# Attention scores from 64-row products, one head on each half of the partitions

### Which function is being tuned?

```python
# q, k, v: (B=4, H=8, S=576, DH=64) float32
scores = (q @ k^T) / 8
rel    = i - j
scores = where((rel >= 0) & (rel < 128), scores - slope[h] * |rel|, -1e9)
attn   = softmax(scores)
x      = (attn @ v) as (B*S=2304, 512)
x      = moe(x)     # top 1 of 8 experts, 512 -> 1024 -> relu -> 512, times the gate
out    = moe2(x)    # all 4 experts, weighted by domain_probs
```

### What was edited?

q and k are laid out with the pair's first head on partitions 0 to 63 and its second on 64 to 127. A head's scores become three 64-row products (hi by hi, hi by lo, lo by hi), issued in turn for the two heads, each head into a PSUM bank of its own. Three banks go round for the scores (0, 1, 4) by head, where two had gone round by duo, and `pv` keeps one bank (5) where it had two. ScalarE casts the high parts of q and k of every pair, GpSimd makes both low parts in one instruction, and the fp32r copies by DMA are gone, as is every second copy on the partitions.

```diff
 BANKS = 2
+SCORE_BANKS = (0, 1, 4)
+PV_BANK = 5
...
         att = [slot0 + PART, extra]
-        qk_sb = place("qk_raw", [P, 2, 2, 2, S], F32, att)
-        qkh = place("qk_split", [P, 3, 2, 2, S], F32R, att)
-        kl = place("k_lo", [P, 2, 2, S], F32R, att)
+        qk_sb = place("qk_raw", [P, 2, 2, S], F32, att)
+        qkh = place("qk_hi", [P, 3, 2, S], F32R, att)
+        qkl = place("qk_lo", [P, 2, 2, S], F32R, att)
         v_sb = place("v", [P, 2, V_COLS], F32, att)
...
         WARM_SECOND = 5
-        PIECES = [(1, 0), (1, 1), (0, 0), (0, 1)]
-        SPLIT_AT = [PIECES[0:2], PIECES[2:4]]
+        CAST_AT = 3
+        FIRST_COLS = ((0, 2 * P), (2 * P, S))
         ZEROS_MADE = 7
...
         SHARE_AT = 18
-        ACT_CASTS = 11
         ALIBI_AT = 8
...
-        def raw_loads_of(n):
-            return 16 if n < 2 else 16 + n // 2 * 32
+        def score_bank(s):
+            return SCORE_BANKS[s % len(SCORE_BANKS)]
...
             def load_qk(p, k):
-                if p < 2:
-                    sp.dma_start(qk_sb[:, k].rearrange("p a h s -> p (a h s)"),
-                                 qk[:, bass.ds(p * (4 * S), 4 * S)]).then_inc(qk_in[k], 16)
-                else:
-                    sp.dma_start(qk_sb[:, k, 1].rearrange("p h s -> p (h s)"),
-                                 qk[:, bass.ds(p * (4 * S) + 2 * S, 2 * S)]).then_inc(qk_in[k], 16)
-                    sp.dma_start(qk_sb[0:DH, k, 0].rearrange("p h s -> p (h s)"),
-                                 qk[0:DH, bass.ds(p * (4 * S), 2 * S)]).then_inc(qk_in[k], 16)
+                sp.dma_start(qk_sb[:, k].rearrange("p a s -> p (a s)"),
+                             qk[:, bass.ds(p * (2 * S), 2 * S)]).then_inc(qk_in[k], 16)
...
-            def load_qk_hi(p):
-                parts = 1 if p >= ACT_CASTS else 2
-                pool.dma_start(qkh[:, hi_buffer(p), 0:parts].rearrange("p a h s -> p (a h s)"),
-                               qk[:, bass.ds(p * (4 * S), parts * 2 * S)]).then_inc(qk_hi[hi_buffer(p)], 16)
             def split_qk(p, k):
...
                 at = hi_buffer(p)
-                if p == 1:
-                    pool.wait_ge(second_hi, 2)
-                else:
+                if p > 1:
                     pool.wait_ge(scores_ready, (p - 1) * QT)
-                if p + 1 < NP:
-                    load_qk_hi(p + 1)
-                if p > 1:
-                    pool.wait_ge(qk_in[k], raw_loads_of(p))
-                    pool.wait_ge(qk_hi[at], (p + 1) // 3 * 16)
-                if p >= ACT_CASTS:
-                    pool.wait_ge(k_cast, 2 * (p - ACT_CASTS + 1))
-                g.tensor_tensor(kl[:, k], qk_sb[:, k, 1], qkh[:, at, 1].bitcast(F32),
-                                ALU.subtract).then_inc(k_split, 1)
-                pool.wait_ge(k_split, p)
-                if p == 1:
-                    pool.wait_ge(second_hi, 4)
-                g.tensor_tensor(qkh[0:DH, at, 0], qk_sb[0:DH, k, 0], qkh[0:DH, at, 0].bitcast(F32),
+                    pool.wait_ge(qk_in[k], (p // 2 + 1) * 16)
+                pool.wait_ge(hi_cast, 2 * p)
+                g.tensor_tensor(qkl[:, k].rearrange("p a s -> p (a s)"), qk_sb[:, k].rearrange("p a s -> p (a s)"),
+                                qkh[:, at].rearrange("p a s -> p (a s)").bitcast(F32),
                                 ALU.subtract).then_inc(qk_lo, 1)
-                pool.wait_ge(qk_lo, p + 1)
...
-            def cast(n, a_, h, done):
-                act.wait_ge(qk_in[n % 2], 16)
-                a.copy(qkh[:, hi_buffer(n), a_, h], qk_sb[:, n % 2, a_, h]).then_inc(done, 1)
-            cast(0, 0, 0, first_q)
-            cast(0, 0, 1, first_q)
-            for a_, h in SPLIT_AT[0]:
-                cast(1, a_, h, second_hi)
+            def cast(n, a_, cols, done):
+                act.wait_ge(qk_in[n % 2], (n // 2 + 1) * 16)
+                if n > 2:
+                    act.wait_ge(scores_ready, (n - 2) * QT)
+                a.copy(qkh[:, hi_buffer(n), a_, cols], qk_sb[:, n % 2, a_, cols]).then_inc(done, 1)
+            for first, end in FIRST_COLS:
+                cast(0, 0, slice(first, end), first_q)
+            cast(1, 1, slice(0, S), hi_cast)
...
                 if j == 0:
-                    for a_, h in SPLIT_AT[1]:
-                        cast(1, a_, h, second_hi)
+                    cast(1, 0, slice(0, S), hi_cast)
                 for b in batch_due(j, EXPS_AT):
...
                     a.activation(exp_l[:, :, 0:E1], shift_l[:], ACT.Exp).then_inc(exps, 1)
-                n = j // QT + 2
-                if j % QT >= QT - 2 and ACT_CASTS <= n < NP:
-                    act.wait_ge(scores_ready, (n - 2) * QT)
-                    act.wait_ge(qk_in[n % 2], raw_loads_of(n))
-                    h = j % QT - (QT - 2)
-                    a.copy(qkh[:, hi_buffer(n), 1, h], qk_sb[:, n % 2, 1, h]).then_inc(k_cast, 1)
+                n, at = j // QT + 2, j % QT - CAST_AT
+                if at in (0, 1) and n < NP:
+                    cast(n, 1 - at, slice(0, S), hi_cast)
                 if j == TURN_EARLY + 1:
...
-            def split_first(h, done):
+            def split_first(i, done):
                 dve.wait_ge(qk_in[0], 16)
-                at = hi_buffer(0)
-                v.tensor_copy(qkh[:, at, 1, h], qk_sb[:, 0, 1, h]).then_inc(first_k, 1)
-                dve.wait_ge(first_k, h + 1)
-                v.tensor_tensor(kl[:, 0, h], qk_sb[:, 0, 1, h], qkh[:, at, 1, h].bitcast(F32), ALU.subtract)
-                dve.wait_ge(first_q, h + 1)
-                v.tensor_tensor(qkh[0:DH, at, 0, h], qk_sb[0:DH, 0, 0, h], qkh[0:DH, at, 0, h].bitcast(F32),
+                at, cols = hi_buffer(0), slice(*FIRST_COLS[i])
+                v.tensor_copy(qkh[:, at, 1, cols], qk_sb[:, 0, 1, cols]).then_inc(first_k, 1)
+                dve.wait_ge(first_k, i + 1)
+                v.tensor_tensor(qkl[:, 0, 1, cols], qk_sb[:, 0, 1, cols], qkh[:, at, 1, cols].bitcast(F32), ALU.subtract)
+                dve.wait_ge(first_q, i + 1)
+                v.tensor_tensor(qkl[:, 0, 0, cols], qk_sb[:, 0, 0, cols], qkh[:, at, 0, cols].bitcast(F32),
                                 ALU.subtract).then_inc(done, 1)
...
                 v.tensor_tensor_reduce(out=sp_sb[0:m, slot, 0:w],
-                                       in0=ps[0:m, s // 2 % BANKS, s % 2 * 2 * P:s % 2 * 2 * P + w],
+                                       in0=ps[0:m, score_bank(s), 0:w],
                                        in1=bias[0:m, h % H, c0:c0 + w], scale=-SCALE, scalar=3.0e38,
...
                 dve.wait_ge(pv_done, j + 1)
-                v.tensor_copy(ot_sb[:, at, 0:m], ps[:, 4 + j % BANKS, 0:m]).then_inc(heads_copied, 1)
+                v.tensor_copy(ot_sb[:, at, 0:m], ps[:, PV_BANK, 0:m]).then_inc(heads_copied, 1)
...
                 m = ROWS[t]
-                pe.wait_ge(scores_masked, 2 * j + 2)
-                for hd in range(2):
-                    if j == 0 and hd == 0:
-                        pe.wait_ge(first_split, 1)
-                    elif t == 0:
-                        if n == 0:
-                            for i in range(WARM_SECOND):
-                                mm(ps[:, 4, 0:2 * P], ident[:], mask[:], start=True, stop=True)
-                        pe.wait_ge(qk_lo, n + 1)
-                    o = ps[0:m, j % BANKS, hd * 2 * P:hd * 2 * P + w]
-                    lhs = qkh[:, hi_buffer(n), 0, hd, t * P:t * P + m]
-                    mm(o, lhs, qkh[:, hi_buffer(n), 1, hd, first:first + w], start=True, stop=False)
-                    last = mm(o, lhs, kl[:, k, hd, first:first + w], start=False, stop=True)
+                pe.wait_ge(scores_masked, 2 * j + 2 * BANKS - 1)
+                if j == 0:
+                    pe.wait_ge(first_split, 1)
+                elif n > 0 and t == 0 or j == 2:
+                    pe.wait_ge(qk_lo, n + 1)
+                at = hi_buffer(n)
+                qh, kh, ql, kl = qkh[:, at, 0], qkh[:, at, 1], qkl[:, k, 0], qkl[:, k, 1]
+                for i, (q_, k_) in enumerate(((qh, kh), (qh, kl), (ql, kh))):
+                    for hd in range(2):
+                        last = mm(ps[0:m, score_bank(2 * j + hd), 0:w], q_[hd * DH:(hd + 1) * DH, t * P:t * P + m],
+                                  k_[hd * DH:(hd + 1) * DH, first:first + w], start=(i == 0), stop=(i == 2))
                 last.then_inc(scores_ready, 1)
...
                     pe.wait_ge(v_loaded[n % 2], (n // 2 + 1) * 16)
-                if j >= BANKS:
-                    pe.wait_ge(heads_copied, j - BANKS + 1)
+                if j > 0:
+                    pe.wait_ge(heads_copied, j)
                 blocks = key_blocks(t)
...
                         c0, v0 = hd * turned_width(t) + i * m, (kb * 2 + hd) * DH
-                        last = mm(ps[hd * DH:(hd + 1) * DH, 4 + j % BANKS, 0:m], v_sb[0:w, n % 2, v0:v0 + DH],
+                        last = mm(ps[hd * DH:(hd + 1) * DH, PV_BANK, 0:m], v_sb[0:w, n % 2, v0:v0 + DH],
```

(15 more changed lines are left out.)

### What does the profiler show before the change?

The page is one execution under the profiler, slowest core; times in us unless marked ns, Lnnn a source line. Parts: engine busy times, 40 slices in busy tenths (PEclk is TensorE's granted clock), DMA queues, the critical chain, the costliest instruction groups (busy, mean ns, idle before and its releaser), DMA issues.

```text
span 1192.5 us, 19315 instructions
## 1 busy us (share of the span) xinstructions
PE 1165.0 (98%) x6456; PEld 1019.9 (86%) x6457; DVE 703.8 (59%) x1589; ACT 436.6 (37%) x920; POOL 799.4 (67%) x541
## 2 busy tenths in 40 slices
PE   7999899999999999999999999999999999999996
PEld 6877777888878889999999999999999999999995
DVE  6777875222222266666666666666666666666664
ACT  6777741111211243333333333333333333333330
POOL 7568775666666766568668776587678676666662
PEclk9999999999999999999999999999999999999999
DMA  9998978788888521222212232122111221111111
GB/s 294 336 316 246 334 271 305 291 321 318 315 316 319 192 72 71 81 80 80 80 71 72 80 115 82 51 90 80 71 71 71 89 107 71 71 58 56 65 36 53
DMA packets 47853, 181.75 MB, mean 152 GB/s; under 512 B 10016, under 2 KB 16160, under 8 KB 32032
## 3 DMA queue, kind: packets, MB, share of 16 engines
q1 hardware_dynamic: 28880, 111.95, 26.9%
q0 software_dynamic: 9536, 56.64, 13.4%
q10 hardware_dynamic: 9360, 12.17, 2.9%
HBM read 161.45 MB, written 19.36 MB: 152 GB/s over the span
## 4 chain that ended last, share of the span: by engine, by line
PE 79%; DMA 7%; issue 5%; POOL 4%; DVE 2%; ACT 1%; POOLq 1%; SPq 0%; DVEq 0%; ACTq 0%
PE ps L1860 33%; PE ps L1803 29%; DMA w_raw<-weights 3%; PE ps L1717 3%; PE ps L1701 3%; PE ps L1630 3%; POOL w_split L647 3%; DMA w_split<-weights 3%; PE ps L1646 2%; PE ps L1614 2%; PE ps L1602 1%; DMA qk_raw<-q_k_turned 1%; PE ps L1603 1%; POOL k_lo L587 0%; PE ps L1756 0%
## 5 line engine op out<-in xcount | busy, mean ns | idle before, releaser
L1556 DVE SCALAR_TENSOR_TENSOR out_sums<-ps,share_token,out_sums 128x512 f32<-128x512 f32 x270 | 202.4, 750 | 130.7 <-PE ps L1860 129.4
L1803 PE MATMUL ps<-x_hi,w_hi 128*128 128x384 f32 x672 | 225.4, 335 | 1.2 <-DVE h_lo L1540 1.2
L1803 PE MATMUL ps<-x_lo,w_hi 128*128 128x384 f32 x672 | 225.4, 335 | 0.0
L1860 PE MATMUL ps<-w_hi,h_hi 128*128 128x512 f32 x576 | 225.4, 391 | 0.0
L1860 PE MATMUL ps<-w_hi,h_lo 128*128 128x512 f32 x576 | 225.1, 391 | 0.0
L1803 PE MATMUL ps<-x_hi,w_lo 128*128 128x384 f32 x672 | 225.1, 335 | 0.0
L1860 PE MATMUL ps<-w_lo,h_hi 128*128 128x512 f32 x576 | 225.0, 391 | 0.0
L765 POOL TENSOR_TENSOR w_lo<-w_raw,w_hi 128x1024 fp32r<-128x1024 f32 x48 | 115.2, 2400 | 157.1 <-ACT w_hi L1030 157.0
L647 POOL TENSOR_TENSOR w_split<-w_raw,w_split 128x2048 fp32r<-128x2048 f32 x30 | 137.9, 4601 | 65.0 <-DMA w_split<-weights 41.0
L1057 ACT ACTIVATE h_hi<-ps 128x384 fp32r<-128x384 f32 x192 | 90.3, 492 | 207.1 <-DVE ps L1525 152.9
L760 POOL TENSOR_TENSOR w_lo<-w_raw,w_hi 128x1024 fp32r<-128x1024 f32 x48 | 116.0, 2416 | 55.2 <-ACT w_hi L1041 55.2
(11 more groups left out here) (233 smaller groups left out, 1862.0 us busy)
## 6 DMA issues: line engine op xcount, KB each, us to landing
w_raw<-weights SPq DMA_DIRECT2D x80, 1024.0 KB, 4.8
w_split<-weights POOLq DMA_DIRECT2D x32, 1024.0 KB, 8.5
qk_split<-q_k_turned POOLq DMA_DIRECT2D x9, 1152.0 KB, 10.2
qk_raw<-q_k_turned SPq DMA_DIRECT2D x14, 576.0 KB, 6.4
v<-v_tiles SPq DMA_DIRECT2D x16, 320.0 KB, 5.6
y_sorted<-y ACTq DMA_DIRECT2D x20, 256.0 KB, 4.4
x_rows<-x_by_expert ACTq DMA_DIRECT2D x19, 256.0 KB, 5.1
x_by_expert<-zeros SPq DMA_DIRECT2D x16, 260.0 KB, 9.4
```

Source lines behind the costliest of these rows:

```text
L1556: v.scalar_tensor_tensor(out=a_, in0=ps[:, 4 + t % 3, :], scalar=share_, in1=a_, op0=ALU.mult, op1=ALU.add).then_inc(acc_done, 1)
L1803: last = mm(ps[:, bank, 0:HALF_T], wt[:, w, c * P:(c + 1) * P], xt[:, c, x, :], start=(k == 0), stop=(k == 3 * KC - 1))
L1860: last = mm(ps[:, 4 + t % 3, :], ht[:, f, t * P:(t + 1) * P], wt[:, f, :], start=(k == 0), stop=(k == n - 1))
```

### How fast was the old version?

| | |
|---|---|
| time, median of 3 runs (lowest to highest) | 1194.38 us (1193.63 to 1199.29) |
| the profiled execution: its own time, its span | 1194.13 us, 1192.5 us |
| busy share of the span | PE 98%, DVE 59%, ACT 37%, POOL 67% |
| granted TensorE clock, mean | 0.998 |
| fp32r copies of q and k (GpSimd's queue) | 9 transfers of 1152 KB, 10.2 us each from issue to landing |
| raw q and k (SyncE's queue) | 14 transfers of 576 KB among others, 6.4 us each |
| v | 16 transfers of 320 KB, 5.6 us each |
| granted clock and DMA share, 20 to 100 us | 1.00; 1.04, 1.08, 1.04 and 0.94 by stretches of 20 us |

### What was expected?

The prediction took TensorE, busy 20.00 of 20.00 us, to set attention's pace. Terms of -8, -4 and -1 us against +3 and +3 summed to -7 us, giving 1187.5 us, range 1181 to 1204.

### What happened to the run time?

About level: a run takes 0.28% more time than it did.

The kernel after takes 1199.88 us (median, 1197.45 to 1202.0) against 1195.95 us (1192.18 to 1202.69) before, timed side by side: ratio 1.0028, 95% interval 1.0015 to 1.0041, so 0.3% slower. The profiled execution spans 1198.2 us, 5.7 us more than the one before.

A forecast was written before the change was run, and what follows sets the result against it.

The forecast's parts named there:

- six half-height products would take one pitch less per duo: Attention scores on TensorE: two heads' products run side by side, saving 0.11 us per duo over 80 duos, -8 us.
- The term for thinner score buffers: Score banks in attention: with one duo less of slack, TensorE waits for VectorE where it normalises and routes, +3 us.
- The casts on ScalarE: ScalarE in attention: two casts a pair, 0.68 us each, in the ten pairs that had none, charged +3 us.
- The waits for inputs: q and k transfers in attention: halved traffic removes most of the input waits, about -4 us.
- the shorter first load: Start of attention: the first load of q and k is half as long, -1 us.
- the result passes to the end: Stages behind attention: they begin when attention ends, so the sum of -7 us reaches the kernel's end.
- The other side that I named: Score products: halves do not overlap, 0.22 us more per duo, +18 us, about 1206 us; slower by over 0.5% had 0.24.

### Why was the prediction wrong?

I forecast 1187.5 us, 0.7% faster, and the kernel became 0.3% slower (1199.88 against 1195.95 us).

**The step that failed: that six half-height products would take one pitch less per duo than four of full height, -8 us, with nothing charged for the change of shape.** The overlap that this rested on is real: the products of the two heads start 3 ns apart, and six take three steps. The forecast put the price of going from full-height to 64-row matmuls and back at nothing. The first product starts 216 ns after the last matmul of the return instead of 28, the transposes start 207 ns after the last product instead of 117, and the second transpose 165 ns after the first instead of 108. With small rests this is 0.36 us a round trip, for 0.12 us won: 0.24 us more in a full-height duo. In the two of five duos that had one such border already it is nothing more, so a calm pair of five duos went from 8.96 to 9.57 us; over the fifteen intervals that is 9 us lost where 8 were to be gained. One half-height product put into the old kernel shows it apart: 1221.45 us, against 1202.4 us with the same product at full height, a difference of 19 us, and in the trace 0.36 us for each round trip. The Trainium skill, "TensorEngine Tiling (Array Packing)", section "Key Properties", says that changing the tiling mode drains the engine, and that different tiles can work in parallel. The trace agrees with the second by the 3 ns, and fits the first by the gaps and by weight loads that no longer run ahead at a border. The old trace had shown such a gap already: in the 64-row duo, where products of 128 rows meet transposes of 64, the transposes started 0.21 us after the product ahead of them, elsewhere 0.09 to 0.12 us. With both at 64 rows that gap is 0.12 us.

**The term for thinner score buffers, +3 us, was of the right kind and about the right size.** The banks alone, in the old kernel, took 1202.49 us, ratio 1.0038, +4.5 us with an interval of 1.4 to 7.8. TensorE waits for VectorE in the pairs with routing work, which go from 9.42 and 9.84 to 10.16 us. In the kernel after the time lost so ahead of the products is 3.7 us in all. That it is the bank and not an input that holds TensorE shows in a kernel in which only the second head waits for it (1198.4 us): in a pair with routing work the first head's products start on time, the second's 0.54 us later, and the pair is no shorter.

**The casts on ScalarE, +3 us, weren't seen.** With two of them a pair from the third pair on in the old kernel, and half of its fp32r copies gone with that, the ratio was 1.0004 (0.9979 to 1.0029). Nine pairs had been without casts, not ten. ScalarE has slack in every calm pair; its busy time there went from 15.48 to 16.74 us of 20, and TensorE waited for it 0.2 us between 20 and 160 us.

**The waits for inputs, -4 us, came in part; the shorter first load, -1 us, fits.** The slowest pair, around the weight transfers, took 11.13 us before and takes 9.69 after. TensorE's first product starts at 7.56 us for 8.33 and the first pair is done 0.9 us earlier. What the pairs lose above their calm length sums to 4.9 us after and 6.8 us before, -2 us with the score banks' waits already in it. Most of this isn't inputs, though: the late inputs of the twelfth interval were 1.6 us, and 3.9 us had been lost between products and transposes, which a longer duo hides. Up to the twelfth interval less traffic gives nothing: with 14 transfers of 1152 KB put in, the intervals stayed the same. Behind it, where the first expert's weights are fetched, the same transfers brought q and k late, and the kernel took 1215.58 us.

**That the result passes to the end held**: attention ends 6.2 us later, the rest takes 1029.7 us for 1030.2. This isn't a law. With the weights fetched later, attention ended 3 us earlier and the kernel was no faster.

**The sum in the trace**: +9 for the longer calm length of a pair, -1 for the start, -2 for what pairs lose above it, +6 in attention. The medians differ by 3.9 us; the profiled execution of the kernel before was 1.8 us below its median.

**The other side that I named was the wrong one**: halves that don't overlap, 1206 us. (Its own terms, 1194.4 + 18 - 5, make 1207.4 before any part of ScalarE's charge.) They overlap, and the change is slower all the same.

The main cause of the slower time is the switch between full-height and 64-row matmuls in each duo: it makes a calm pair 0.61 us longer, 9 us in all, and the score banks that VectorE must clear sooner take 3.7 us more, while the earlier start and the waits that fell away give back less. But the two don't add up. A kernel with the banks and the casts and with full-height products took 1201.91 us, ratio 1.0047 (1.0031 to 1.0064), no faster than the whole change with 1.0028 (1.0015 to 1.0041). Its calm pairs are short again at 8.96 us, but then VectorE has less time for each pair: with the banks alone 9.1 us are lost ahead of the products where the kernel after loses 3.7. So the switches hide most of what the banks would cost, and taking the switches out alone wouldn't have made the change a gain, as far as this kernel shows, which kept the longer first load and half of the copies. How much of the 3.3 us (ratio 1.0028) belongs to each of the two therefore stays open.

### What carries over to other kernels?

Half-height products pay only when enough of them stand together to carry the change of shape: here three steps, one fewer than at full height, gained 0.12 us against 0.36 us. Look in the trace of before for the gap where the kernel already changes shape, and put it in the sum for each border that the change adds, less those that it removes. When a packing needs a bank of its own for each head, count what becomes of the buffering: one duo less, alone in the old kernel, cost as much as the whole change (ratios 1.0038 and 1.0028, with intervals that overlap).

### What did the runs show of the hardware that I had not expected?

- The two row halves take their products independently. With one head's three products all ahead of the other's in the program, the two heads' first products still started 10 ns apart, and a calm pair took 9.60 us instead of 9.57. The Trainium skill, "TensorE: Matmul & The Clock Gate", section "Step-by-step: what each phase is for", says that matmuls stay in program order; across row halves this trace shows otherwise.
- A single 64-row product among full-height ones costs 0.36 us more than the same product at 128 rows (1221.45 us against 1202.4 for 64 of them). At such a border the weights aren't loaded ahead: the first product starts 2 ns after its weight load does, where full-height neighbours have it 27 to 117 ns ahead.
- A late input costs more than its wait. Where ScalarE waited 6.14 us for q and k, TensorE had no matmul for about 5 us, and its granted clock was 0.50, that is 1.2 GHz, from 149.1 to 186.6 us, although matmuls ran again from 150.5 us on; two pairs took 20.65 and 16.69 us for about 10. That execution took 1219.31 us, and the kernel 1215.58 us in the median.
